# Attention values for two heads in the halves of TensorE's array, and their denominators in a pass of their own

## What was changed

Heads are taken in pairs. In odd rounds TensorE multiplies the exponentials of both heads by their values, with weights of 64 columns: the even head's result goes to partitions 0 to 63 of `o_ps`, the odd head's to 64 to 127, and the two heads' matmuls alternate. ScalarE copies this to `o_sb`. In even rounds TensorE multiplies the same exponentials by 64 columns of ones, again one head in each half, and overwrites `o_ps` with the denominators of both heads. Logarithm, exponential and normalization then run once a pair, over 128 partitions. The exponentials of four heads are kept in place of two, the maxima's transpose goes to another bank, the last pair's denominators and normalization move into the first group of the dense layers, and the split of the first dense input columns moves one round earlier.

```diff
+        def probs(h):
+            return (probsT[:, 0, :], probsT[:, 1, :], probs_c[:, :], probs_d[:, :])[h % PROBS]
+        def pairs_done(h):
+            return h // 2 + 1
...
         # ScalarE
-            def take_den(h):
-                act.wait_ge(s_o, h + 1)
-                act.wait_ge(s_shift, min(h + 3, HEADS))
-                wait(act, s_xT_sb, h)
-                act.activation(den[own(h), :, :], o_ps[rest(h), :, :], ACT.Ln, bias=tiny[rest(h), :]).then_inc(s_den, 1)
-                act.wait_ge(s_den, h + 1)
-                act.activation(den[own(h), :, :], den[own(h), :, :], ACT.Exp, scale=-1.0).then_inc(s_inv, 1)
+            def take_values(j):
+                act.wait_ge(s_o, j + 1)
+                wait(act, s_xT_sb, j)
+                act.activation(o_sb[:, :, :], o_ps, ACT.Copy).then_inc(s_o_sb, 1)
+            def take_den(j):
+                act.wait_ge(s_total, j + 1)
+                wait(act, s_xT_sb, j)
+                act.activation(den, o_ps, ACT.Ln, bias=tiny[:, :]).then_inc(s_den, 1)
+                act.wait_ge(s_den, j + 1)
+                act.activation(den, den, ACT.Exp, scale=-1.0).then_inc(s_inv, 1)
...
-                if r >= 1:
-                    take_den(r - 1)
+                if r >= 2:
+                    if r % 2 == 0:
+                        take_values((r - 2) // 2)
+                    else:
+                        take_den((r - 3) // 2)
...
         # VectorE
-            def norm(h):
-                dve.wait_ge(s_inv, h + 1)
-                at = h // HPB * SEQ
-                dve.tensor_tensor(xT[own(h), h % HPB // 2, at:at + SEQ].rearrange("p (a n) -> p a n", a=2),
-                                  o_ps[own(h), :, :], den[own(h), :, :], ALU.mult).then_inc(s_xT_sb, 1)
+            def norm(j):
+                dve.wait_ge(s_inv, j + 1)
+                at = 2 * j // HPB * SEQ
+                dve.tensor_tensor(xT[:, j % KD, at:at + SEQ].rearrange("p (a n) -> p a n", a=2),
+                                  o_sb[:, :, :], den, ALU.mult).then_inc(s_xT_sb, 1)
...
         # TensorE
-            def weigh_ready(h):
-                pe.wait_ge(s_v[h % SLOTS], 32 * (h // SLOTS + 1))
-                pe.wait_ge(s_exp, 3 * h + 3)
-            def weigh(h, a, t):
+            def weigh_ready(j):
+                wait(pe, s_v_ones, 5 if j == 0 else 0)
+                for h in (2 * j, 2 * j + 1):
+                    pe.wait_ge(s_v[h % SLOTS], 32 * (h // SLOTS + 1))
+                pe.wait_ge(s_exp, 6 * j + 6)
+                wait(pe, s_den, j)
+            def stream(h, a, t):
                 q0, end = max(t * P, a * HALF), a * HALF + HALF
                 at = PT_AT[t] + q0 - t * P
-                return mm(o_ps[:, a, q0 - a * HALF:HALF], v_sb[:, h % SLOTS, t, :], probsT[:, h % 2, at:at + end - q0],
-                          start=t == 0, stop=t == (2, QT - 1)[a])
+                return o_ps[own(h), a, q0 - a * HALF:HALF], probs(h)[:, at:at + end - q0]
+            def weigh(h, a, t):
+                o, p = stream(h, a, t)
+                return mm(o, v_sb[:, h % SLOTS, t, :], p, start=t == 0, stop=t == (2, QT - 1)[a])
+            def total(j):
+                pe.wait_ge(s_o_sb, j + 1)
+                for a in range(2):
+                    tiles = (range(3), range(QT))[a]
+                    for t in tiles:
+                        for h in (2 * j, 2 * j + 1):
+                            o, p = stream(h, a, t)
+                            last = mm(o, ones_short if t == QT - 1 else ones_v, p, start=t == 0, stop=t == tiles[-1])
+                last.then_inc(s_total, 1)
...
-                wait(pe, s_xT_sb, min(r, HEADS))
+                if r % 2 == 0 and r >= 2:
+                    total((r - 2) // 2)
                 if c:                                   # after: only where r is odd
+                    weigh_ready(r // 2)
                     for t in range(QT):
-                        weigh(r, 1, t)
+                        for h in (r - 1, r):
+                            weigh(h, 1, t)
                 if a:
                     transpose_max(r + 2)
                 if c:
                     for t in range(3):
-                        last = weigh(r, 0, t)
+                        for h in (r - 1, r):
+                            last = weigh(h, 0, t)
                     last.then_inc(s_o, 1)
...
                 for f in range(FC):                     # the dense layers' group
                     up(g, f)
+                    if not routes and f == 1:
+                        total(PAIRS - 1)
```

More of the change, by code:

```diff
@@ L32 @@
 SLOTS = 4
+PROBS = 4
 QW = QT * P
@@ L140, in build @@
             k_two = sb("k_two", [P, SLOTS, QW], FP32R, tmp)
-            v_sb = sb("v_sb", [P, SLOTS, QT, VW], FP32, tmp)
-            neg_max = sb("neg_max", [P, 2, QT], FP32, tmp)
-            max_cols = sb("max_cols", [P, 2, K_COL], FP32, tmp)
+            v_sb = sb("v_sb", [P, SLOTS, QT, DH], FP32, tmp)
+            probs_d = sb("probs_d", [P, PT_W], FP32, tmp)
         with ExitStack() as tmp:
@@ L188, in build @@
             xs_lo = sb("xs_lo", [P, DM], FP32R, tmp)
+        with ExitStack() as tmp:
+            sb("hold_aux", [P, DM], FP32, tmp)
+            o_sb = sb("o_sb", [P, 2, HALF], FP32, tmp)
+            max_cols = sb("max_cols", [P, 2, K_COL], FP32, tmp)
+            neg_max = sb("neg_max", [P, 2, QT], FP32, tmp)
         x2 = sb("x2", [P, GT, XW], FP32)
@@ L215, in build @@
         h_sb = sb("h_sb", [P, EFF], FP32)
+        with ExitStack() as tmp:
+            probs_c = sb("probs_c", [P, PT_W], FP32, tmp)
         hT_hi = sb("hT_hi", [P, EFF], FP32R)
+        ones_v, ones_short = (h_sb[:, SEQ + n * DH:SEQ + (n + 1) * DH] for n in range(2))
         den = h_sb[:, 0:SEQ].rearrange("p (a n) -> p a n", a=2)
@@ L232, in build @@
         o_ps = banks[:, 3072:4096].rearrange("p (a n) -> p a n", a=2)[:, :, 0:HALF]
-        maxT_ps = ps7[:, 512 - P:512]
+        maxT_ps = ps4[:, 512 - P:512]
         acc = [banks[:, 512 * d:512 * d + GN] for d in range(KD)]
@@ L260, in build @@
         s_inv = sem("s_inv")
+        s_o_sb = sem("s_o_sb")
+        s_total = sem("s_total")
         s_v_ones = sem("s_v_ones")
@@ L333, in own @@
             return slice(h % 2 * DH, h % 2 * DH + DH)
-        def rest(h):
-            return own(h + 1)
+        def probs(h):
+            return (probsT[:, 0, :], probsT[:, 1, :], probs_c[:, :], probs_d[:, :])[h % PROBS]
+        def pairs_done(h):
+            return h // 2 + 1
         def early_of(t):
@@ L365, in load_v @@
             def load_v(h, s):
-                sp.dma_start(v_sb[:, s, 0:4, own(s)],
+                sp.dma_start(v_sb[:, s, 0:4, :],
                              v[h:h + 1, 0:4 * P, :].rearrange("a (t p) d -> p (a t) d", p=P)).then_inc(s_v[s], 16)
-                sp.dma_start(v_sb[0:SEQ - 4 * P, s, 4, own(s)],
+                sp.dma_start(v_sb[0:SEQ - 4 * P, s, 4, :],
                              v[h:h + 1, 4 * P:SEQ, :].rearrange("a s d -> (a s) d")).then_inc(s_v[s], 16)
@@ L381, in _ @@
             load_qk(1, 1)
[L382 to L385, removed]
+            for h in range(HEADS + 2):
+                if h - 2 >= SLOTS - 1:
+                    wait(sp, s_o, pairs_done(h - 2 - SLOTS))
+                    load_v(h - 2, (h - 2) % SLOTS)
                 if h + 2 < HEADS:
@@ L398, in _ @@
                     sp.dma_start(noise_sb[:, :, :], noise.rearrange("(t p) e -> p t e", p=P)).then_inc(s_small, 16)
-                if h % 4 == 1 and h >= 5:
+                if h % 4 == 1 and 5 <= h < HEADS:
                     load_pair(0, h // 4)
@@ L529, in _ @@
                 low_parts(h)
-                if h % 2 == 1:
-                    split_chunk(0, h // 2 - 1)
-            split_chunk(0, CPW - 1)
+                if h >= 4 and h % 2 == 0:
+                    split_chunk(0, h // 2 - 2)
+            for c in range(CPW - 2, CPW):
+                split_chunk(0, c)
             def scatter(g):
@@ L549, in _ @@
                 if c == 10:
-                    pool.wait_ge(s_xT_sb, HEADS)
+                    pool.wait_ge(s_xT_sb, PAIRS)
                 split_chunk(1, c)
@@ L624, in exp @@
                 if g == 0:
-                    wait(act, s_o, h - 1)
-                    act.activation(probsT[:, h % 2, 0:SEQ].rearrange("p (a n) -> p a n", a=2), colT_ps[0], ACT.Exp,
+                    if h >= PROBS:
+                        act.wait_ge(s_total, pairs_done(h - PROBS))
+                    act.activation(probs(h)[:, 0:SEQ].rearrange("p (a n) -> p a n", a=2), colT_ps[0], ACT.Exp,
                                    scale=0.125).then_inc(s_exp, 1)
@@ L629, in exp @@
                     at = SEQ + 512 * (g - 1)
-                    act.activation(probsT[:, h % 2, at:at + 512], colT_ps[g], ACT.Exp, scale=0.125).then_inc(s_exp, 1)
-            def take_den(h):
-                act.wait_ge(s_o, h + 1)
-                act.wait_ge(s_shift, min(h + 3, HEADS))
-                wait(act, s_xT_sb, h)
```

(55 more changed lines are left out.)

## What the kernel has to compute

```python
scores = scale * np.matmul(q, k.transpose(0, 1, 3, 2))        # (4, 8, 576, 576)
mask = block_i >= block_j                                     # blocks of 64 positions
scores = np.where(mask, scores, -1e9)
scores = scores - np.max(scores, axis=-1, keepdims=True)
attn = np.exp(scores)
attn = attn / (np.sum(attn, axis=-1, keepdims=True) + 1e-09)
out = np.matmul(attn, v)                                      # float32
...
x = out.transpose(0, 2, 1, 3).reshape(2304, 512)              # into the dense layers
```

## The kernel as it stood

| what | value |
|---|---|
| profiled execution, own time | 1198.86 us |
| its span | 1197.1 us |
| TensorE busy (matmuls) | 1158.4 us, 97% |
| TensorE weight loads | 1048.0 us, 88% |
| VectorE busy | 483.1 us, 40% |
| ScalarE busy | 471.8 us, 39% |
| GpSimd busy | 493.3 us, 41% |
| exponentials times values, the matmuls (L1290) | 512 instructions, 103.2 us |
| their weight loads (L1290) | 512 instructions, 87.5 us |

### Its profile

The page is one execution under the profiler, slowest core; times in us unless marked ns, Lnnn a source line. Parts: engine busy times, 40 slices in busy tenths (PEclk is TensorE's granted clock), DMA queues, the critical chain, the costliest instruction groups (busy, mean ns, idle before and its releaser), DMA issues. The chain is left out here.

```text
span 1197.1 us, 20763 instructions
## 1 busy us (share of the span) xinstructions
PE 1158.4 (97%) x6347; PEld 1048.0 (88%) x6348; DVE 483.1 (40%) x1073; ACT 471.8 (39%) x861; POOL 493.3 (41%) x494
## 2 busy tenths in 40 slices
PE   5999999899999999999999989999999999999995
PEld 4899999799999999999999877888888888888884
DVE  6666666453454453544457353111111111111630
ACT  4777777543434344343433322222223222222221
POOL 6555555480010020200146358900544799803722
PEclk9999999999999999999999999999999999999998
DMA  5655544300000010100113274211514555113974
GB/s 143 187 171 166 162 140 123 120 28 1 1 36 18 0 53 0 53 0 8 46 71 115 97 252 148 71 44 44 182 47 175 170 198 184 44 44 115 343 210 71
DMA packets 84660, 122.09 MB, mean 102 GB/s; under 512 B 33408, under 2 KB 33408, under 8 KB 84608
## 3 DMA queue, kind: packets, MB, share of 16 engines
q1 hardware_dynamic: 65344, 78.35, 20.7%
q0 software_dynamic: 7168, 21.05, 5.8%
q10 hardware_dynamic: 12096, 22.03, 5.5%
HBM read 87.68 MB, written 33.72 MB: 101 GB/s over the span
## 5 line engine op out<-in xcount | busy, mean ns | idle before, releaser
L522 POOL TENSOR_TENSOR W<-raw,W 128x512 fp32r<-128x512 f32 x160 | 208.3, 1302 | 13.3
L520 POOL TENSOR_SCALAR W<-raw 128x512 fp32r<-128x512 f32 x160 | 101.4, 634 | 187.2 <-DMA raw<-w_all 185.8
L1031 DVE TENSOR_TENSOR hT_lo<-ps,hT_hi 128x512 fp32r<-128x512 f32 x82 | 52.8, 686 | 270.7 <-ACT hT_hi L730 270.7
L542 POOL DMA_INDIRECT x_sorted<-x,rows_of x30 | 30.3, 1011 | 288.4 <-DVE rows_of L982 277.0
L676 ACT ACTIVATE h_abs<-ps 128x384 f32<-128x384 f32 x96 | 47.3, 493 | 235.9 <-PE ps L1337 225.6
L1335 PE MATMUL ps<-x_hi,W 128*128 128x384 f32 x384 | 131.5, 342 | 2.7 <-DVE g_sb L917 1.4
L1422 PE MATMUL ps<-W,xs_hi 128*128 (+1 forms) x320 | 130.5, 408 | 2.9 <-DVE xs_lo L1025 2.7
L917 DVE SCALAR_TENSOR_TENSOR g_sb<-ps,h_abs 128x384 f32<-128x384 f32 x96 | 53.5, 558 | 196.4 <-ACT h_abs L680 195.1
L1448 PE MATMUL ps<-W,hT_hi 128*128 (+1 forms) x328 | 129.2, 394 | 2.1 <-DVE hT_lo L1031 2.1
L1449 PE MATMUL ps<-W,hT_hi 128*128 (+1 forms) x328 | 128.6, 392 | 0.0
L1337 PE MATMUL ps<-x_hi,W 128*128 128x384 f32 x384 | 128.5, 335 | 0.0
(11 more groups left out here) (228 smaller groups left out, 2329.8 us busy)
## 6 DMA issues: line engine op xcount, KB each, us to landing
raw<-w_all SPq DMA_DIRECT2D x80, 512.0 KB, 6.9
xs<-x_sorted ACTq DMA_DIRECT2D x40, 256.0 KB, 2.7
y_packed<-y_sb ACTq DMA_DIRECT2D x40, 256.0 KB, 2.0
q_raw<-qT SPq DMA_DIRECT2D x64, 144.0 KB, 2.9
k_raw<-kT SPq DMA_DIRECT2D x64, 144.0 KB, 3.0
out<-y_high SPq DMA_DIRECT2D x18, 256.0 KB, 5.9
y_packed<-zeros SPq DMA_DIRECT2D x17, 256.0 KB, 3.1
v_sb<-v SPq DMA_DIRECT2D x32, 128.0 KB, 2.2
```

The source lines that it names most:

```text
L522: pool.tensor_tensor(W[:, buf, 1, at], raw[buf][c // 2][:, c % 2, :], hi.bitcast(FP32), ALU.subtract).then_inc(s_w, 1)
```

## A guess before measuring

The prediction took TensorE to bound the attention stage: 1,200 us, plus 13 us for the rounds, minus 3 us at the handover, gave 1,210 us, with a range of 1,190 to 1,292 us and a chance of 0.60 for slower.

## On the chip

Slower: a run takes 0.54% more time than it did.

The changed kernel took 1207.97 us (median of five runs, 1204.96 to 1208.33) against 1200.24 us for the kernel before: a ratio of 1.0054, with a 95% interval of 1.0038 to 1.0070, or 7.7 us slower.

A forecast was written before the change was run, and what follows sets the result against it.

The forecast's parts named there:

- the price of a round: Attention stage, each round's exponentials times values on TensorE: likeliest an overlap with some lag, estimated 0.4 us a round, 13 us in all.
- the gain at the handover: Handover from attention to the dense layers: TensorE's waits of 2.42 us and 1.26 us mostly go, say 3 us back.
- What bounds the stage: Attention stage: TensorE is the limit, busy for all 80.00 us, so savings on VectorE and ScalarE are off the path.
- a lag of the second head behind the first: Half-width matmuls: the second head's first instruction stands behind both of the first head's; part of 0.4 us a round.
- small matmuls: Half-width matmuls of a round: small ones hide little; part of the 0.4 us a round, no size of its own.
- changes of width: TensorE's array changes between whole and half width several times a pair of heads; part of the 0.4 us a round.
- The bad case: The halves don't overlap: 5.80 us a round instead of 2.90 us, 32 rounds add 93 us, 1,293 us.
- waits of 2.42 and 1.26 us: TensorE before the last head waits 2.42 us for a normalization, then 1.26 us for the last input columns' split; both mostly go.

## Review

### Why the prediction was right

The forecast was 1,210 us, slower; 1,207.97 us was measured. The direction holds, and so does the range, which at 1,190 to 1,292 us was wide. That the size fits so well is partly luck: one cause behind the price of a round doesn't exist and another was not named, and the gain at the handover was put too low.

**What bounds the stage.** TensorE was said to set the pace, so that what ScalarE and VectorE save counts for nothing. This fits: TensorE is busy for 79.89 of 80.00 us after the change, and the kernel got slower although ScalarE was busy for 14 us less. But it holds only for what the change saved. VectorE's shift by the maxima, which the change left alone, came to hold TensorE up, as the next paragraph shows.

**The main cause.** The change doubles the matmul instructions for exponentials, and the two halves of the array run them at once: thirty-two half-width instructions take 2.92 us where sixteen full-width ones took 2.90 us. What made the kernel slower lies around them: a pair of rounds (one for the values of two heads, one for their denominators) went from 13.34 to 14.13 us, 0.79 us more, or 10.3 us over the 13 pairs of the steady stretch. Of these 0.79 us, 0.345 us are the trip to full width and back for the maxima's transpose, which stands in the middle of the half-width values; 0.315 us are waits for VectorE, which come because in even rounds that transpose moved to the end of the round and VectorE's shift by the maxima no longer finishes before the next scores need it; 0.13 us are the two passes themselves. Two runs give this split. With both the trip and the waits taken away (the transpose behind the values, and a shift of 128 columns in place of 640, which leaves the maxima out for the other queries) a pair took 13.47 us and the kernel 1194.83 us, 0.4% faster than before. With the transpose moved alone a pair took 14.10 us and the kernel 1205.51 us: the trip was saved, but a second wait came in its place. Why the trip costs time, whether the engine empties or the next weights come late, no run separates.

**The price of a round.** The forecast put 0.4 us on each round, 13 us in all, for a lag of the second head behind the first, for small matmuls, and for changes of width. The measured 0.395 us agrees, but the 0.4 us was a guess that no row of the trace gave, and the lag, the first step of the argument, failed: the heads' instructions start within 0.01 us of each other, and the second head's first instruction doesn't wait for both of the first's. Small matmuls can account for no more than the 0.13 us a pair of the passes. The change of width was a true term: with the denominators cut into five pieces, four more trips cost 0.31 us each. The waits were missed: the change moves the transpose, and the prediction didn't ask what the shift behind it would then delay.

**The bad case.** 1,293 us was priced for halves that don't overlap. Giving each head's instructions in one block showed that such a loss is real but smaller: 1263.86 us in one run, since about three instructions still overlap wherever one head's block follows the other's.

**The handover.** A gain of 3 us was forecast, from waits of 2.42 and 1.26 us. The waits gave 1.49 and 1.26 us, another of 0.29 us went, and a gain that wasn't foreseen joined them: before, the wait of 2.42 us was followed by a stretch at a mean granted clock of 0.63, and the last product took 4.66 us; after, the clock held at 1.00, and it took 2.89 us. This term was too small by about 1.8 us. At the last matmul of the dense layers' first half, where all that the forecast priced has been paid, the profiled execution of the changed kernel was 6.1 us behind and not 10; the other 3.1 us of its 9.2 came later.

**What stays open.** From that matmul to the end the profiled execution took 3.1 us more (542.5 in place of 539.4), though the change touches nothing there. At the start of the experts TensorE waited 3.96 us in place of 2.65 us for a split of the input, and a mean clock of 0.77 (706 to 716 us) stood in place of 0.92 (700 to 710 us):

```profile
706.00:716.00 10.00, 10.00 (x36) 8.04 (x36) 2.73 (x13) 1.50 (x3) 6.79 (x8) 0.77 0.99 359
```

```profile
700.00:710.00 10.00, 9.80 (x44) 7.78 (x43) 2.39 (x12) 1.25 (x4) 7.33 (x8) 0.92 0.98 349
```

The first of these lines, busy time by engine, is of the changed kernel, the second of the kernel before. This is probably a matter of the single execution: in the five other changed kernels, which are the same in this stretch, it took 537.3, 538.9, 540.6, 540.8 and 542.2 us, to both sides of the 539.4 us before. Two of the five runs of the changed kernel took 1205 us and three 1208 us.

### What to carry to other kernels

Two half-width matmul streams in the two halves of the array cost TensorE hardly more than one of full width (2.92 us against 2.90), if they take turns in the program; given in blocks they lost most of that (3.75 of 5.8 us a pair). Keep such a pass in one piece, since a single full-width instruction in its middle cost 0.25 us in place of 0.11 us, and the trip as a whole about 0.3 us. When a step moves to the end of a round, follow the chain behind it (here transpose, shift, next scores) up to its next reader: here the wait cost nearly as much as the trip, and moving the transpose alone only exchanged one for the other.

### What the runs showed of the hardware

Instructions of the two halves don't keep program order between them: where a block of the odd head's instructions followed a block of the even head's, an odd head's matmul started 0.16 us ahead of an even head's that stands earlier in the program. "TensorE: Matmul & The Clock Gate", The mechanism, in the Trainium skill has matmuls start in strict program order; the measurement differs, and it decides.

A VectorE instruction on five columns, 0.17 us by itself, took 1.26 and 1.42 us when a GpSimd instruction of 1.4 us began just before it, and ended with it. The pair's normalization, with both operands in SBUF, took 1.30 us on average beside GpSimd's weight splits and 0.74 us once, where GpSimd was idle; before, with one operand in PSUM, it took 0.755 us. Once the normalization began 0.02 us ahead of a split; then it took 0.76 us, and the split 1.87 us in place of 1.28.

Changing TensorE between whole and half width costs time that shows in the distance to the next start and hardly in an instruction's length: the transpose in the middle of the pass lasts 0.32 us in place of 0.27, while a trip out and back costs about 0.3 us. "TensorEngine Tiling (Array Packing)", Key Properties, in the Trainium skill says that a change of tiling mode drains the engine; the cost in the trace fits that, but no run shows the drain itself.
